# Retention stage: eight whole-tile slots, value products on VectorE, weight low halves on GpSimd

**Profile.** How to read it: one execution, slowest core, us unless ns; L and a number is a source line. 1 busy time by engine, 2 the same in 40 slices (tenths; PEclk the granted TensorE clock), 3 DMA queues, 4 the chain that set the end, 5 groups by cost and what they waited for, 6 DMA issues and landing times.

```text
span 686.4 us, 9956 instructions
## 1 busy us (share of the span) xinstructions
PE 669.1 (97%) x4032; PEld 560.4 (82%) x4032; DVE 302.1 (44%) x482; ACT 217.4 (32%) x393; POOL 145.4 (21%) x129
## 2 busy tenths in 40 slices
PE   4998999999999999999999999999999999999998
PEld 4877788888888888988888888888888888888897
DVE  3445775073172262177534433444333543434443
ACT  1344554153152252222223322233222332222322
POOL 4677044134033038089200000000000000000000
PEclk9999999999999999999999999999999999999999
DMA  8999310000000001043000100001000010000100
GB/s 297 314 372 356 104 59 1 0 1 1 0 1 1 0 32 32 17 144 116 1 0 26 37 0 0 0 0 61 0 0 0 0 61 0 0 0 0 62 0 32
DMA packets 21920, 36.54 MB, mean 53 GB/s; under 512 B 2048, under 2 KB 11264, under 8 KB 21888
## 3 DMA queue, kind: packets, MB, share of 16 engines
q1 hardware_dynamic: 21168, 35.73, 14.7%
q10 hardware_dynamic: 720, 0.36, 0.2%
HBM read 31.36 MB, written 4.72 MB: 53 GB/s over the span
## 4 chain that ended last, share of the span: by engine, by line
PE 91%; ACT 3%; DVE 2%; issue 2%; DMA 1%; POOL 0%; SPq 0%; ACTq 0%; POOLq 0%
PE psum L853 29%; PE psum L840 28%; PE psum L792 15%; PE psum L761 11%; PE psum L699 2%; PE psum L735 2%; PE psum L774 2%; PE psum L713 1%; PE psum L729 1%; ACT lnT L467 1%; DMA kv<-kv 1%; DVE solu L610 1%; ACT junk L456 1%; ACT solu L450 1%; ACT win L420 0%
## 5 line engine op out<-in xcount | busy, mean ns | idle before, releaser
L840 PE MATMUL psum<-ys,w 128*128 128x512 f32 (+1 forms) x960 | 208.4, 368 | 0.0
L853 PE MATMUL psum<-w,gs 128*128 128x512 f32 x864 | 207.8, 390 | 0.2
L840 PEld LDWEIGHTS psum<-ys,w 128*128 128x128 f32 x960 | 169.0, 188 | 31.0
L853 PEld LDWEIGHTS psum<-w,gs 128*128 128x128 f32 x864 | 161.2, 188 | 33.6 <-DVE gs L654 0.8
L650 DVE SCALAR_TENSOR_TENSOR gate<-ramp 128x512 f32<-128x512 f32 (+1 forms) x80 | 57.4, 718 | 166.7 <-ACT ramp L501 166.7
L761 PE MATMUL psum<-win,xs 128*128 128x512 f32 x432 | 103.2, 394 | 0.0
L761 PEld LDWEIGHTS psum<-win,xs 128*128 128x128 f32 x432 | 79.8, 188 | 16.0
L501 ACT ACTIVATE ramp<-psum 128x512 f32<-128x512 f32 (+1 forms) x80 | 44.3, 554 | 144.6 <-PE psum L840 144.6
L792 PE MATMUL psum<-lnT,wout 128*128 128x512 f32 x384 | 88.7, 391 | 0.7 <-DVE lnT L618 0.7
L509 ACT ACTIVATE gs<-gate 128x512 fp32r<-128x512 f32 (+1 forms) x80 | 47.1, 589 | 125.7 <-DVE gate L652 125.7
L792 PEld LDWEIGHTS psum<-lnT,wout 128*128 128x128 f32 x384 | 71.6, 188 | 17.0 <-issue 2.3
(11 more groups left out here) (53 smaller groups left out, 410.8 us busy)
## 6 DMA issues: line engine op xcount, KB each, us to landing
kv<-kv SPq DMA_DIRECT2D x16, 512.0 KB, 6.3
qk<-qk SPq DMA_DIRECT2D x15, 512.0 KB, 5.5
out<-stage SPq DMA_DIRECT2D x18, 256.0 KB, 2.1
w_raw<-w_in SPq DMA_DIRECT2D x16, 256.0 KB, 2.7
w_raw<-w_out SPq DMA_DIRECT2D x16, 256.0 KB, 3.0
win_raw<-w_in SPq DMA_DIRECT2D x4, 512.0 KB, 6.8
wout_raw<-w_out SPq DMA_DIRECT2D x4, 512.0 KB, 6.5
qk<-qk SPq DMA_DIRECT2D x6, 256.0 KB, 5.2
```

The lines of the kernel that those rows point to most:

```text
L840: last = pe.matmul(ps_a[f % 4][:, 0:wide], w[:, a, k * P:(k + 1) * P], ys[:, x, k, 0:wide], start=(k == 0 and (a, x) == (0, 0)), stop=(k = ...
L853: last = pe.matmul(ps_o[t][:], gs[:, c % GS, x, t * P:(t + 1) * P], w[:, a, :], start=(c == 0 and (x, a) == (0, 0)), stop=(c == K2 - 1 and ...
```

**Timings so far.**

| what | value |
|---|---|
| time, median of 3 | 688.42 us (687.25 to 688.55) |
| the profiled execution: time, span | 688.18 us, 686.4 us |
| TensorE, VectorE, ScalarE, GpSimd busy over the span | 97%, 44%, 32%, 21% |
| TensorE busy in 10 to 20, 50 to 60, 60 to 70 us | 8.78, 8.82, 9.03 us of 10 each |
| DMA share in 30 to 40, 50 to 60, 60 to 70 us | 1.00, 0.95, 0.88 |
| retention ends, first product of the first layer | 74.31 us |

**Task.**

```python
# retention: B, H, S, D = 4, 8, 576, 64
gamma = 1.0 - 2.0 ** (-5.0 - np.arange(H))
Dmat = np.where(rel >= 0, gamma[:, None, None] ** rel[None, :, :], 0.0)   # rel = row - column
attn = np.matmul(scale * np.matmul(q, k.transpose(0, 1, 3, 2)) * Dmat, v)
# first expert layer: x is [2304, 512], w_in [512, 1024], w_out [1024, 512]
h = x @ w_in
e = np.exp(h - np.max(h, axis=-1, keepdims=True))
solu = h * e / (np.sum(e, axis=-1, keepdims=True) + 1e-09)
y = ((solu - mu) / np.sqrt(var + 1e-06) * g_ln) @ w_out
# second expert layer: w_in [512, 2048], w_out [2048, 512]
h = y @ w_in2
g = np.where(h >= 1, h, np.where(h <= -1, 0.0, (h + 1) ** 2 / 4))
out = g @ w_out2
```

**Patch.** The slots of whole tiles become eight for all batches together (two lie in space that `wout` uses later), so a tile is loaded two batches ahead. The value products go from GpSimd to VectorE, each after the mask of the step before. The low halves of `w_in` go from VectorE to GpSimd, each after the q product of its step; all of `w_in` is loaded after the first two batches' tiles, and the first of the four splitting steps is (2, 0) instead of (1, 4). Mask, steps and value decays come in one load, the second of ScalarE's queue, and ScalarE runs one small `Copy` ahead of its loop.

```diff
 RESIDENT = 5
+TILE_SLOTS = 8
+TABLES = P + NT * PAIRS + NT * HEADS
...
-        qk_s, kv_s = [], []
-        for t, (_, nq) in enumerate(SEQ_TILES):
-            qk_s.append(at(f"qk{t}", c, [2, PAIRS, nq])); c += 2 * PAIRS * nq
-            if t < FULL:
-                kv_s.append(at(f"kv{t}", c, [2, DM])); c += 2 * DM
+        qk_slots, kv_slots = [], []
+        for j in range(TILE_SLOTS):
+            at_hi = col_wout + (j - 6) * 4 * DM
+            col = c if j < 6 else at_hi
+            qk_slots.append(at(f"qk{j}", col, [2, PAIRS, P]))
+            kv_slots.append(at(f"kv{j}", col + 2 * DM, [2, DM]))
+            if j < 6:
+                c += 4 * DM
+        assert col_wout + (TILE_SLOTS - 6) * 4 * DM <= col_wout + K1 * DM
+        qk_tails = []
+        for j in range(2):
+            qk_tails.append(at(f"qk_tail{j}", c, [2, PAIRS, TAIL])); c += 2 * PAIRS * TAIL
         v_tail = at("v_tail", c, [DM]); c += DM
         qdec = at("qdec", c, [PAIRS * SEQ]); c += PAIRS * SEQ
-        qsteps = at("qsteps", c, [NT, PAIRS]); c += 24
-        vdec = at("vdec", c, [NT, HEADS]); c += NT * HEADS
-        mask = at("mask", c, [P]); c += P
+        tables = at("tables", c, [TABLES]); c += -(-TABLES // 8) * 8
+        mask = tables[:, 0:P]
+        qsteps = tables[:, P:P + NT * PAIRS].rearrange("p (t c) -> p t c", t=NT)
+        vdec = tables[:, P + NT * PAIRS:TABLES].rearrange("p (t c) -> p t c", t=NT)
...
-        WIN_AT = ((1, 4), (2, 2), (3, 0), (3, 2))
+        WIN_AT = ((2, 0), (2, 2), (3, 0), (3, 2))

         def step(b, t):

...
             r0 = b % 2 * TAIL if t == FULL else 0
             return slice(r0, r0 + SEQ_TILES[t][1])

-        def values(t, cols):
-            return v_tail[:, cols] if t == FULL else kv_s[t][:, 1, cols]
+        def place(b, t):
+
+            j = b * FULL + t
+            return j % TILE_SLOTS, j // TILE_SLOTS
+
...
+            for b in range(2):
+                for t in range(FULL):
+                    if (b, t) != (0, 0):
+                        load_qk(b, t)
+                        load_kv(b, t)
+                load_qk(b, FULL)
+                if b == 0:
+                    load_tail_values(0)
+            for k in range(KM):
+                load_win(k)
+            for dst, src in ((idn, ident), (gln, g_ln)):
+                sp.dma_start(dst[:], src).then_inc(consts_in, 16)
+            for b in range(2, BATCH):
+                for t in range(FULL):
+
+                    sp.wait_ge(out_done, step(b - 2, t) + 1)
                     load_qk(b, t)
                     load_kv(b, t)
-                    if (b, t) in ((1, 2), (2, 0), (2, 3), (3, 1)):
-
-                        k = ((1, 2), (2, 0), (2, 3), (3, 1)).index((b, t))
-                        if k:
-                            sp.wait_ge(win_in, k * 16)
-                        load_win(k)
-            for dst, src in ((idn, ident), (gln, g_ln)):
-                sp.dma_start(dst[:], src).then_inc(consts_in, 16)
+
+                sp.wait_ge(out_done, step(b - 2, FULL) + 1)
+                load_qk(b, FULL)
+            load_tail_values(2)
             for i in range(K1 // 2):
                 load_wout(i)

...
             def decayed(b, t):
                 t0, nq = SEQ_TILES[t]
-
-                q = qk_s[t][:, 0].rearrange("p c q -> p (c q)")
+                q = qk_of(b, t)[:, 0].rearrange("p c q -> p (c q)")
                 if (b, t) == (0, 0):
                     half = 2 * nq
                     pool.wait_ge(first_dec, 16)
...
                     return
                 if b == 0:
                     pool.wait_ge(qdec_made, t)
-                pool.wait_ge(qk_in[t], 16 * (b + 1))
+                pool.wait_ge(*qk_landed(b, t))
                 pool.tensor_tensor(q, q, qdec[:, PAIRS * t0:PAIRS * (t0 + nq)], ALU.mult).then_inc(q_ready, 1)

-            def decayed_values(b, t):
-                if (b, t) == (0, 0):
-                    pool.wait_ge(vdec_in, 16)
-                if t < FULL:
-                    pool.wait_ge(kv_in[t], 16 * (b + 1))
-                elif b % 2 == 0:
-                    pool.wait_ge(tail_in, 16 * (b // 2 + 1))
-                else:
-                    return
-                v = (kv_s[t][:, 1, :] if t < FULL else v_tail[:]).rearrange("p (h c) -> p h c", h=HEADS)
-                dec = vdec[:, t, :].unsqueeze(2).to_broadcast([P, HEADS, HDIM])
-                pool.tensor_tensor(v, v, dec, ALU.mult).then_inc(v_ready, 1)
+            def lo_win(k):
+                pool.wait_ge(win_hi, k + 1)
+                pool.tensor_tensor(win[:, 1, k, :], win_raw[:, k, :], win[:, 0, k, :].bitcast(F32),
+                                   ALU.subtract).then_inc(win_lo, 1)

             for b in range(BATCH):
                 for t in range(NT):
                     decayed(b, t)
-                    decayed_values(b, t)
+                    if (b, t) in WIN_AT:
+                        lo_win(WIN_AT.index((b, t)))
...
             act.sem_inc(out_kept, FREE)
             half = 2 * P
             act.dma_start(qdec[:, 0:half], q_decay[:, 0:half]).then_inc(first_dec, 16)
+            act.dma_start(tables[:], const_tables).then_inc(tables_in, 16)
             act.dma_start(qdec[:, half:2 * half], q_decay[:, half:2 * half]).then_inc(qdec_in, 16)
-            act.dma_start(qsteps[:], q_steps).then_inc(qsteps_in, 16)
-            act.dma_start(mask[:], causal).then_inc(mask_in, 16)
-            act.dma_start(vdec[:], v_decay).then_inc(vdec_in, 16)


             def keep_state(b, t):
...
             act.wait_ge(zeroed, 4)
+            act.activation(st(0, VAR), minus_half[:], ACT.Copy)
             for b in range(BATCH):
                 for t in range(NT):
                     if t < UPDATES:
...
-            dve.wait_ge(first_dec, 16)
-            dve.wait_ge(qdec_in, 16)
-            dve.wait_ge(qsteps_in, 16)
-            decay_of(1)
+            def decayed_values(b, t):
+                if t < FULL:
+                    dve.wait_ge(*kv_landed(b, t))
+                elif b % 2 == 0:
+                    dve.wait_ge(tail_in, 16 * (b // 2 + 1))
+                else:
+                    return
+                v = values(b, t, slice(0, DM)).rearrange("p (h c) -> p h c", h=HEADS)
+                dec = vdec[:, t, :].unsqueeze(2).to_broadcast([P, HEADS, HDIM])
+                dve.tensor_tensor(v, v, dec, ALU.mult).then_inc(v_ready, 1)
...
-            def lo_win(k):
-                dve.wait_ge(win_hi, k + 1)
-                dve.tensor_tensor(win[:, 1, k, :], win_raw[:, k, :], win[:, 0, k, :].bitcast(F32),
-                                  ALU.subtract).then_inc(win_lo, 1)
-
...
+            dve.wait_ge(tables_in, 16)
+            dve.wait_ge(first_dec, 16)
+            dve.wait_ge(qdec_in, 16)
+            decay_of(1)
+            decayed_values(0, 0)
             for b in range(BATCH):
                 for t in range(NT):
                     if (b, t) == (BATCH - 1, NT - 1):
                         lo_x(0)
                     mask_scores(b, t)
+                    if step(b, t) + 1 < STEPS:
+                        decayed_values(*divmod(step(b, t) + 1, NT))
                     if b == 0 and t + 2 < NT:
                         decay_of(t + 2)
-                    if (b, t) in WIN_AT:
-                        lo_win(WIN_AT.index((b, t)))
```

More of the change, by code:

```diff
@@ L71, in decay_tables, with build @@
     q = q[:, :, :P].transpose(1, 0, 2).reshape(P, PAIRS * P)
-    return f(q), f(steps.transpose(1, 2, 0)), f(v), f(mask), f(np.eye(P))
-def build(nc, qk, kv, v_tails, w_in, w_out, g_ln, w_in2, w_out2, q_decay, q_steps, v_decay, causal, ident, out):
+    tables = np.concatenate([mask, steps.transpose(1, 2, 0).reshape(P, NT * PAIRS), v.reshape(P, NT * HEADS)], axis=1)
+    return f(q), f(tables), f(np.eye(P))
+def build(nc, qk, kv, v_tails, w_in, w_out, g_ln, w_in2, w_out2, q_decay, const_tables, ident, out):
     with ExitStack() as ctx:
@@ L162, in sem @@
             return ctx.enter_context(nc.semaphore(name))
[L164 to L167, removed]
+        tables_in, consts_in = sem("tables_in"), sem("consts_in")
+        qdec_in, qdec_made = sem("qdec_in"), sem("qdec_made")
+        qk_in = [sem(f"qk_in{j}") for j in range(TILE_SLOTS)]
+        kv_in = [sem(f"kv_in{j}") for j in range(TILE_SLOTS)]
+        qk_tail_in = [sem(f"qk_tail_in{j}") for j in range(2)]
         tail_in, first_in, first_dec = sem("tail_in"), sem("first_in"), sem("first_dec")
-        win_in, w2_in = sem("win_in"), sem("w2_in")
+        w2_in = sem("w2_in")
+        win_in = [sem(f"win_in{k}") for k in range(KM)]
         wout_in = [sem(f"wout_in{i}") for i in range(K1 // 2)]
@@ L207, in rows_at, with qk_of, kv_of, qk_landed @@
             return slice(r0, r0 + SEQ_TILES[t][1])
-        def values(t, cols):
-            return v_tail[:, cols] if t == FULL else kv_s[t][:, 1, cols]
+        def place(b, t):
+            j = b * FULL + t
+            return j % TILE_SLOTS, j // TILE_SLOTS
+        def qk_of(b, t):
```

(71 more changed lines are left out.)

**Estimate beforehand.** The prediction took TensorE to set retention's pace. It summed 688.4 - 6.6 + 22.3 + 8 = 712 us at most, 704 without the slow products, and predicted 710 us, 699 to 717.

**Outcome.** The kernel now needs 3.4% more time.

| | before | after |
|---|---|---|
| time, median | 688.06 us (687.25 to 688.55) | 711.28 us (710.62 to 712.13) |
| ratio, 95% interval | | 1.034 (1.032 to 1.036) |
| profiled execution: time, span | 688.18, 686.4 us | 712.13, 709.9 us |
| first product of the first layer | 74.31 us | 98.03 us |
| mean granted clock of TensorE | 1.00 | 0.978 |

The kernel became 23.2 us slower. In the profiles the first layer begins 23.7 us later (98.03 - 74.31) and the spans differ by 23.5 us: all of the loss lies in retention.

What follows compares the result with a forecast made beforehand.

Steps and rivals of the forecast that it cites:

- 5.6 us a wait: Retention, four steps: TensorE has nothing while copy 0.5, high half 1.05, low half 2.5, q product 1.27, handing over 0.25 run.
- The half-rate products after each wait: Retention: TensorE slow again after each idle stretch, about 1.5 to 2 us more each, up to 8 in all.
- 2 at the start: Start of retention: value product no longer waits for a fifth small load, scores start earlier; saves about 2 us.
- 4.6 of later waits: Later retention: saved as low halves leave VectorE and eight slots load ahead; about 4.6 us.
- a pace read off one batch: Retention: TensorE undisturbed takes 14.02 us from score products to the same a batch later; stage would end near 69.7 us.
- The low half of 2.14 us: Retention: VectorE's low half standing ahead of a mask, where most of the 4.6 us of waits was placed.

Runs made afterwards that it cites:

- the best order: Changed kernel with two tail buffers, high halves at other steps and low halves on GpSimd two q products later: 685.52 us.

**Why the prediction was right.**

The forecast was 710 us, 699 to 717, and slower with a chance of 0.92. Measured: 711.28 us, against 688.06.

**The main cause: GpSimd's order.** The change puts the low half of a part of `w_in` into GpSimd's program ahead of the next tile's q product, and the low half waits for ScalarE. TensorE, whose next scores need that q, stood for 20.7 us in four waits. Moving only the low halves to GpSimd in the kernel before gave 711.97 us; in the changed kernel, putting only them back on VectorE gave 688.50 us, and keeping them on GpSimd but behind two more q products 691.16 us. The forecast added copy, high half, low half, q product and hand-overs to 5.6 us a wait, 22.3 in all. Measured were 5.1 to 5.3 us a wait: high half 1.05, low half 2.34 (2.5 was taken from the same operation in a later stage), q product 1.23, some 0.2 of handing over, and what was left of the copy before them, 0.26 us or 0.47.

**The half-rate products after each wait.** The forecast gave them up to 8 us and said that this was likelier than not. It was so: scores took 2.08 us after each wait instead of 1.09. With TensorE's waits filled by products nobody needs, the time fell by 7.3 us (711.28 to 703.94), though the scores still began when q was ready.

**The saving was too large in the forecast.** It took off 6.6 us: 2 at the start, and 4.6 of later waits, most of them masks that wait behind a low half on VectorE. The start was about right: in the best order, with the tables in three loads again, the kernel took 687.33 us against 685.52. Of the 4.6 us next to nothing came. It was the distance to a pace read off one batch. In the trace of the kernel before, TensorE stands for 4.2 us from 14 us on, and only 2.4 of them are waits for masks (scores L699, masks L564, output products L729 and L735; "issue" is a stand for which the profile names no releaser):
```profile
PE psum L699 <- DVE ret L564: 2.4, 3, 1.2
PE psum L735 <- issue: 0.7, 1, 0.7
PE psum L729 <- issue: 0.7, 1, 0.7
PE psum L699 <- issue: 0.4, 1, 0.4
```
The low half of 2.14 us that the forecast named was the longest of four; the others took 1.23 to 1.39. With a second buffer for the tail values it makes no difference whether VectorE (685.99 us) or GpSimd, two q products later (685.92 us), does the low halves. The masks no longer wait, but the value products, now on VectorE, become longer beside GpSimd's work, and TensorE's updates wait for them: 2.5 us in all, by the timeline of the kernel in which high and low halves were both moved to other steps. All the savings together were 2.1 to 2.9 us in the best orders (685.3 to 685.9 us).

**The errors cancelled.** The cost was over-counted too. The order, with all that hangs on it, cost 25.4 us (711.28 - 685.92), or 27.1 with the second tail buffer in both kernels (712.97 - 685.92), and not 30. The traces add up to the same: from 14 us on TensorE stood for 22.5 us in the changed kernel and 4.2 in the one before, 18.3 more; with 7.3 for the clock that is 25.6, less about 2 at the start, against 23.2 measured. So the mechanism was right, but that 710 us lay within 1.3 us of the measured time is partly luck.

**What the forecast did not see.** The loads run two batches ahead, but there is one buffer for the tail values, so those of batches 2 and 3 are asked for last and landed 13 us after their issue in the kernel with the low halves two q products later. In the kernel as changed, that costs nothing (712.97 us with a second buffer), because the long waits come first. Once the low halves are out of the way it costs 5.2 us (691.16 against 685.92): 3.3 us of wait, and half-rate products behind it. It also did not see that value products on VectorE and low halves on GpSimd slow each other.

**The parts that moved nothing.** Value products on VectorE or on GpSimd gave 685.52 and 685.26 us, the waits for them giving way to waits for q; the early ScalarE copy, with and without, 685.52 and 685.55 us. The eight slots were not tried alone. With the low halves back on VectorE they, the value products, the merged load and the early copy together gave 688.50 us, and 685.99 us once the tail had its second buffer.

**What to carry to other kernels.**

Before moving an operation to an idler engine, read what stands behind it in that engine's program: an operation that waits for a third engine holds up all that follows, and GpSimd's busy share of 21% said nothing about that. Look also at what the moved operation will run beside: here it made VectorE's products longer. Price a wait of the bottleneck engine with what its clock loses after it. When transfers are made to run ahead, look for the one load that cannot, since it now queues behind all the others; and after mending one wait, profile again, for it may have hidden the next.

**What the runs showed of the hardware.**

TensorE's clock fell after the four waits of 5.1 to 5.3 us, after one of 3.3 us and after the two longer waits of the kernel with the low halves one product later (3.0 us each), and stayed at 1.00 after the two shorter ones there (up to 1.9 us). The cost of a wait thus jumps: the scores after it took 2.08 us or 1.16 us. It may not jump every time: with the low halves back on VectorE, where the profiled execution has one wait of 3.7 us and a mean clock of 0.995, four of the ten executions had 0.995, one 0.998 and five 1.000; how long TensorE waited in those is not known.

VectorE's products of two SBUF operands became longer when GpSimd worked beside them. In the kernel with the low halves two products later:
```profile
65.33 2.37 POOL L376 TENSOR_TENSOR win<-win_raw,win 128x1024 fp32r<-128x1024 f32 x1 [7.30 <-ACT win L450]
...
66.66 1.59 DVE L587 TENSOR_TENSOR kv<-kv,tables 128x512 f32<-128x512 f32 x1
...
67.65 1.73 POOL L372 TENSOR_TENSOR qk<-qk,qdec 128x512 f32<-128x512 f32 x1
68.17 1.27 DVE L599 TENSOR_TENSOR ret<-psum,tables 128x512 f32<-128x512 f32 x2
```
A value product takes 0.68 us by itself and took 1.59 us here, ending 0.6 us after GpSimd's low half (66.66 + 1.59 = 68.25 against 67.70). GpSimd's q product became longer too, 1.73 us instead of 1.27. The two masks, with one operand in PSUM, took their usual 1.27 us beside a q product. The Trainium skill, page "SBUF — State Buffer", section "Who interferes with whom", says that a VectorE instruction with two SBUF inputs contends with a GpSimd instruction that reads SBUF, and that one with at most one such input, outside VectorE's 2-port modes, does not; the trace agrees.

Transfers that were asked for earlier took longer to land: 13.9 us (median) for a 512 KB load of `kv` after, 6.3 us before, while the rate from 20 to 40 us rose only from 352 to 405 GB/s. That this comes from more transfers under way at once is likely, and was not tried by itself.
